# Ranks and positions of a routed chunk one dense tile later, with the scatters in the last four tiles of the chunk

### What is the reference?

```python
# attention, batch 2, 8 heads, 768 positions, head dimension 64, 6 hash bits
mask = q_bucket[:, :, :, None] == k_bucket[:, :, None, :]
scores = np.where(mask, scale * np.matmul(q, k.transpose(0, 1, 3, 2)), -1000000000.0)
attn = softmax(scores)                      # by rows, 1e-09 added to the sum
x = np.matmul(attn, v)                      # to 1536 x 512
# dense network, w_in 512 x 2048, w_out 2048 x 512
h = x @ w_in
g = np.where(h >= 1, h, np.where(h <= -1, 0.0, (h + 1) ** 2 / 4))
x = g @ w_out
# experts: 8 of 512 x 1024 x 512, each token to its top two
noisy_logits = x @ w_gate + np.log1p(np.exp(x @ w_noise)) * noise
top2 = np.argpartition(-noisy_logits, 2, axis=1)[:, :2]
for e in range(E):
    for k in range(2):
        mask = top2[:, k] == e
        out[mask] += top2_w[mask, k, None] * (np.maximum(x[mask] @ w1[e], 0.0) @ w2[e])
```

### What was edited?

The rank matmuls and the position chain move from dense tile f = 10 to f = 11. The scatters of the four token tiles move from f = 11 to 14 to f = 12 to 15, each behind the gate addition of its tile. In the code behind the loop, GpSimd waits for the last first-layer result and then issues the loads of the first expert's weights; that code is not touched.

```diff
-        F_SOFTPLUS, F_RANK, F_XT = 7, 10, 11
+        F_SOFTPLUS, F_RANK, F_XT = 7, 11, 11
...
             for ch in range(1, NCH):
                 for f in range(F_XT, NF):
                     glue(NF * ch + f)
-                    if f < F_XT + CH:
-                        scatter(CH * (ch - 1) + f - F_XT)
+                    if f > F_XT:
+                        scatter(CH * (ch - 1) + f - F_XT - 1)
```

### What did one profiled run look like?

The page is one execution under the profiler, slowest core; times in us unless marked ns, Lnnn a source line. Parts: engine busy times, 40 slices in busy tenths (PEclk is TensorE's granted clock), DMA queues, the critical chain, the costliest instruction groups (busy, mean ns, idle before and its releaser), DMA issues.

```text
span 959.3 us, 12924 instructions
## 1 busy us (share of the span) xinstructions
PE 900.4 (94%) x4192; PEld 713.2 (74%) x4193; DVE 361.8 (38%) x618; ACT 338.5 (35%) x511; POOL 365.9 (38%) x265
## 2 busy tenths in 40 slices
PE   8999999999999999999999966999999999999960
PEld 6667676767668888878887855888888888888850
DVE  5666777786602233233323251222222222222234
ACT  3455555565444344334433320222222222222210
POOL 2013323210127622125222537800530755765555
PEclk9899999999999999999999978999999999999995
DMA  4235445431118999994000297711834879796658
GB/s 100 72 94 141 129 126 130 104 71 36 41 54 260 267 291 291 291 289 136 22 1 1 78 340 254 272 44 44 309 129 140 286 275 359 248 341 227 205 159 275
DMA packets 161710, 166.17 MB, mean 173 GB/s; under 512 B 47908, under 2 KB 117124, under 8 KB 161672
## 3 DMA queue, kind: packets, MB, share of 16 engines
q1 hardware_dynamic: 132856, 96.27, 33.6%
q0 software_dynamic: 19968, 54.53, 17.9%
q10 hardware_dynamic: 8848, 14.88, 4.5%
HBM read 110.45 MB, written 51.95 MB: 169 GB/s over the span
## 4 chain that ended last, share of the span: by engine, by line
PE 87%; DMA 4%; POOL 3%; DVE 2%; issue 2%; ACT 1%; POOLq 0%; ACTq 0%; DVEq 0%
PE ps_po L1466 15%; PE ps_scores L1442 15%; PE ps_po L1266 12%; PE ps_scores L1254 7%; PE ps_ab L1316 4%; PE ps_ab L1315 4%; PE ps_ab L1317 4%; PE ps_scores L1330 4%; PE ps_scores L1332 4%; PE ps_scores L1331 4%; PE ps_scores L1238 4%; PE ps_scores L1451 3%; PE ps_ab L1221 2%; DMA w_raw<-in_moe_w_dram 2%; PE ps_po L1429 1%
## 5 line engine op out<-in xcount | busy, mean ns | idle before, releaser
L586 POOL TENSOR_TENSOR w_lo<-w_raw,w_hi 128x2048 fp32r<-128x2048 f32 (+1 forms) x47 | 180.2, 3836 | 150.0 <-DMA w_hi<-in_moe_w_dram 49.7
L1266 PE MATMUL ps_po<-probs,v_sums 128*128 128x258 f32 (+1 forms) x384 | 141.2, 491 | 1.6 <-ACT o_sums L790 1.6
L641 POOL TENSOR_TENSOR h_gate<-h_quad,h_over 128x512 f32<-128x512 f32 x48 | 61.7, 1286 | 157.1 <-ACT h_quad L819 156.7
L960 DVE TENSOR_REDUCE row_max<-ps_scores 128x1 f32<-128x768 f32 x96 | 91.6, 956 | 66.7 <-PE ps_scores L1238 66.2
L1266 PEld LDWEIGHTS ps_po<-probs,v_sums 128*128 128x128 f32 x384 | 67.3, 191 | 60.2 <-issue 55.0
L1175 DVE TENSOR_SCALAR h_relu<-ps_scores 128x512 f32<-128x512 f32 x27 | 18.7, 692 | 243.3 <-PE ps_scores L1442 243.3
L778 ACT ACTIVATE probs<-ps_scores 128x768 f32<-128x768 f32 x96 | 77.7, 810 | 81.5 <-PE ps_scores L1254 81.5
L620 POOL TENSOR_TENSOR X_T<-o_sums,row_rinv 64x512 f32<-64x512 f32 (+1 forms) x32 | 33.3, 1060 | 149.8 <-DMA row_rinv<-rr_dram 149.7
L1466 PE MATMUL ps_po<-w_hi,h_T_hi 128*128 x216 | 87.2, 404 | 0.0
L1020 DVE TENSOR_TENSOR gT_lo<-h_gate,gT_hi 128x512 fp32r<-128x512 f32 x48 | 33.2, 693 | 141.7 <-ACT gT_hi L824 141.7
L1442 PE MATMUL ps_scores<-w_hi,x_T_hi 128*128 x216 | 84.9, 393 | 1.6 <-DVE x_T_lo L1170 1.6
(11 more groups left out here) (172 smaller groups left out, 1503.8 us busy)
## 6 DMA issues: line engine op xcount, KB each, us to landing
w_raw<-in_moe_w_dram SPq DMA_DIRECT2D x32, 1024.0 KB, 7.2
w_hi<-in_moe_w_dram POOLq DMA_DIRECT2D x32, 1024.0 KB, 7.5
rows_dram<-zero_row SPq DMA_DIRECT2D x1, 26624.0 KB, 96.2
done_dram<-zero_row SPq DMA_DIRECT2D x1, 7936.0 KB, 123.4
x_rows<-rows_dram ACTq DMA_DIRECT2D x29, 256.0 KB, 4.5
done_dram<-y_rows ACTq DMA_DIRECT2D x27, 256.0 KB, 2.1
w_hi<-in_moe_w_in_dram POOLq DMA_DIRECT2D x8, 512.0 KB, 4.4
w_raw<-in_moe_w_in_dram SPq DMA_DIRECT2D x8, 512.0 KB, 3.8
```

The lines of the kernel that those rows point to most:

```text
L586: return pool.tensor_tensor(w_lo[:, slot, bass.ds(at, n)], w_raw[:, slot, bass.ds(at, n)], w_hi[:, slot, bass.ds(at, n)].bitcast(F32), ALU ...
L960: dve.reduce_max(mx[:, h % 2, t:t + 1], s_bank(s), AX_X).then_inc(s_max_made, 1)
L1266: ins = pe.matmul(ps_po[:, at:end], VS[:, n % 2, c, :], Pf[:, g % 3, at:end], start=(c == 0), stop=(c == QT - 1))
```

### How fast was the old version?

| what | value |
| --- | --- |
| median of three runs | 957.84 us (957.57 to 960.22) |
| the profiled execution, its own time | 961.11 us |
| its span in the profile | 959.3 us |
| TensorE busy | 900.4 us, 94% |
| VectorE busy | 361.8 us, 38% |
| ScalarE busy | 338.5 us, 35% |
| GpSimd busy | 365.9 us, 38% |
| mean granted TensorE clock | 0.97 of full speed |
| share of the chain of work that ended last | PE 87%, DMA 4%, POOL 3%, DVE 2% |

### What happened to the run time?

New time over old: 0.998, so close to no change.

The changed kernel took 958.01 us (median of 20 runs, 956.46 to 961.06) beside 960.15 us for the kernel before (20 runs, 957.48 to 963.04). The ratio is 0.998, with a 95% interval of 0.9972 to 0.9988: 1.9 us faster, 1.2 to 2.7 us. The forecast of 1.1 us is just outside that interval; the range of times, 955.0 to 958.8 us, held the measured one.

A forecast was written before the change was run, and what follows sets the result against it. TensorE was taken to pace the dense stage, with last-chunk routing on the chain of waits. 1.9 us gained less about 0.8 us given back made 1.1 us net: 956.7 us, range 955.0 to 958.8 us.

The forecast's parts named there:

- The gain: Dense stage, second and third chunks: both 0.95 us TensorE waits for the chosen-expert mask close, 1.9 us less on the path.
- The scatters in the dense tiles: Dense tiles, GpSimd: a pair of scatters ends well before the next gate, so moving it one tile is free.
- The delay of the first weight load: End of third chunk: a scatter pair, 2.4 us, precedes the load's issue; it lands 2.4 us or somewhat more later.
- The slack of 1.88 us: VectorE's idle time after subtracting the first weight quarter, before last-chunk routing could go on; the later load uses it up.
- This counts in full: Last chunk's routing lies on the chain of waits, so its delay, 0.5 to 1.5 us, taken as 0.8, counts whole.
- the second term of the sum: About 0.8 us given back: last chunk's positions, eight scatters and first routed block delayed by the later first weight load.
- The way to the other side: Last scatter pair delays first weight load 4 us or more, over 2 us passes the slack; time ends near 959 us.

### Why was the prediction right?

The kernel became 1.9 us faster (ratio 0.998, interval 0.9972 to 0.9988), because TensorE no longer waits in the dense stage, before the rank matmuls, for the mask of chosen experts that VectorE makes: two waits of 0.95 us are gone. As far as the intervals can tell, that is the whole of the gain: with the ranks and positions alone moved the ratio was 0.9984 (0.9972 to 0.9997), with the scatters alone moved 0.9999 (0.9989 to 1.0009).

- **The gain: right to the digit.** The prediction took two waits of 0.95 us out of the dense stage, 1.9 us. TensorE's busy time from 400 to 550 us, a stretch in which it sets the pace, rose from 148.10 to 150.00 us, and the rank matmuls stand in the trace without a wait. With the ranks and positions alone moved, the kernel gained 1.5 us between the medians (0.3 to 2.7 us by the interval of its ratio), which agrees with the length of the two gaps.
- **The scatters in the dense tiles: right.** It said that moving a pair of scatters by one tile costs nothing there. TensorE stayed busy for all of that stretch of 150 us. Even with the scatters left in tiles 11 to 14, where GpSimd waits 2.56 us for the positions and starts one gate addition late, no gap came up on TensorE.
- **The delay of the first weight load: right in cause, undersized.** It foresaw 2.4 us between the last gate addition and the issue of the load, and 2.46 us were added (1.24 to 3.70 us). It expected the landing to slip by 2.4 us "or somewhat more". VectorE's split of the first weight quarter, which waits for the load, slipped by 3.9 us against the last dense matmul (2.52 to 6.43 us), because the load itself also took 8.11 us instead of 6.67 us. Whether the scattered rows ahead of it in its own queue or SyncE's load of the second raw quarter beside it lengthened it, no run separates. The slack of 1.88 us behind the split was used up, and the positions came 1.9 us later, not 0.5 to 1.5 us. Over the traces they were made 9.9 to 10.9 us after the last dense matmul in the three kernels with the old place of the scatters, and 12.0 to 12.3 us after it in the four traces with each pair one tile later.
- **"This counts in full": wrong.** The prediction took the delay of the last chunk's positions to pass whole into the time. This is the step that failed, and it is why the forecast gain of 1.1 us fell short of the measured 1.9 us. The prediction followed the positions to the eight scatters and took the landing of the last scatter as a fixed length. It is not: it took 6.42 us before and 3.78 us after (3.80 us in a second trace). SyncE loads the first expert's raw weights in four quarters, one after the other, beside the scatters and in a queue of its own. Before, the second quarter was issued 2.55 us behind GpSimd's first loads and took 12.27 us, and the fourth started together with the last scatter. With GpSimd's loads later, the second quarter was issued just ahead of them and took 5.60 us, and the fourth started 7.1 us before the last scatter. When the last scatter started, the fourth quarter had 6.54 us to go before and 1.28 us after. What the positions lost, the landing gave back. With the ranks and positions alone moved, the fourth quarter started 4.7 us before the last scatter and had 4.24 us to go, and the landing took 5.95 us; so it is what is left of the quarter that counts, more than the moment at which it starts.
- **Shown by holding the raw quarter back.** With the fourth quarter held back until the scatters had landed, the landing took 2.71 us with the old and with the new place of the scatters, and then the new place did cost (ranks and positions at their old place in both kernels): the first routed matmul came 2.05 us later, and the time was 961.18 against 958.31 us. So the loss that the prediction saw is real, and a gain of about the same size, which it did not see, hides it.
- **Luck.** Two errors of opposite sign stand in the second term of the sum: the delay of the positions was 1.9 us instead of 0.8 us, and the landing, 2.6 us shorter, was not in it. That the forecast came within 0.8 us of the measured gain owes something to this. The forecast time of 956.7 us started from a median of three runs, 957.84 us; over 20 runs the kernel before took 960.15 us, and from there the same sum would have given 959.1 us.
- **The way to the other side.** It named a delay of the load of 4 us or more, with over 2 us beyond the slack, for about 959 us. The split's delay of 3.9 us came near to that, and the kernel still gained. With another pair of scatters in front of the load, the last scatter started a further 2.6 us later, and 2.3 to 2.6 us of that did go through to the first routed matmul; the median was 1.8 us above that of the whole change.

The Trainium skill, DMA: Bandwidth & Descriptors, section "Queues, rings and completion order", says that each DMA engine takes turns between its queues packet by packet. The landings that grow and shrink with the other queue's load (6.42, 3.78 and 2.71 us) agree with queues that share the engines. Turns in even portions are not what the traces show: from 557 to 560 us before, GpSimd's queue took all of the engines' time while the second raw quarter waited in SyncE's queue; from 556 to 558 us after, SyncE's queue took 96.9% of it while GpSimd's loads waited. No run shows what sets these portions.

What stays open: counted from the last dense matmul, the traces give the moved scatters a little more than they cost. The first routed matmul starts 1.18 us sooner in the whole change and 0.85 us sooner with the scatters alone, while the timed runs give the scatters alone nothing (0.9999). Of the 1.18 us, 0.46 us is that the first transposes took 0.67 us at a granted clock of 1.00 instead of 1.13 us at 0.50. In the second trace of the same kernel they took 1.13 us again, so this part changes from run to run. The rest, and the 0.85 us, are smaller than what the interval, 1 us on either side, can tell from nothing. Open too is why holding the quarter back in the kernel before brought the first routed matmul 1.8 us forward and the median only 0.9 us, which its interval (0.9984 to 1.0006) does not tell from nothing.

### What carries over to other kernels?

A wait of the pacing engine in a steady stage was worth its length here, and moving its consumer by one iteration was enough to close it. Look then at what the last iteration hands over to the next stage. A DMA's time to landing is not a constant to be added to a sum: before moving an issue by a few microseconds, list the other queues' transfers in that stretch, what starts each of them, which of them will now go first, and how much of each is left when yours starts. When a foreseen cost doesn't show, test whether it was absent or paid back; holding back the transfer that is suspected of hiding it tells the two apart.

### What did the runs show of the hardware?

Of loads of 1,024 KB in two queues, the one that was issued first took most of the engines' time at first, and the other one waited. SyncE's second raw quarter took 12.27, 12.35 and 10.70 us from its issue to the issue of the next in the three kernels in which it was issued 2.4 to 2.6 us behind GpSimd's first loads. In the four traces in which it was issued 0.02 to 0.15 us ahead of them it took 5.4 to 5.6 us. The queues in the kernel before, from 557 to 560 us (queue, kind: packets, MB, share of 16 engines):

```profile
q0 software_dynamic: 301, 1.18, 105.8%
```

In these 3 us SyncE's queue, in which the second raw quarter had been issued at 556.88 us, moved nothing. In the kernel after, from 556 to 558 us, it is the other way round:

```profile
q1 hardware_dynamic: 163, 0.66, 96.9%
q0 software_dynamic: 2, 0.01, 1.1%
```

The landing of the last scatter, from its start, grew with what was left of the fourth raw quarter at that moment: 2.71 us with the quarter not yet issued, 3.25 us with 0.26 us to go, 3.78, 3.80 and 3.89 us with 1.28, 1.30 and 1.60 us, 5.95 us with 4.24 us, and 6.42 us with 6.54 us.

One reading of the profile misleads. In the trace before, the wait of the first scatter behind the dense stage (8.60 us) is put down to a raw weight load. By the code that scatter waits for the positions, which ended at 569.08 us; the load had by chance landed 0.05 us later. The trace after names the positions:

```profile
568.09 1.03 POOL L649 DMA_INDIRECT rows_dram<-X,pos  x1 [10.54 <-DVE pos L1071]
```
